# The head of a gated scan: small constants on another queue, one wait fewer, and products of ones ahead of the first chunk

## The edit

The four small loads are issued by ScalarE, on its own queue, with a semaphore of its own for the lower bound; SyncE issues its eight chunk loads in one run. ScalarE's first operation no longer waits for GpSimd's constants. VectorE computes `f_mul` and `f_add` as soon as the lower bound is there. TensorE runs 44 products of a 128x128 matrix of ones with itself into a bank that nothing reads, once GpSimd has written that matrix. TensorE's wait for `mark["hT"]` is moved from ahead of the first chunk to ahead of the first product that reads `turn_en`.

```diff
+        lb_in = sem("lb_in")
...
+        ONES_B = 3
+        WARM = 44
...
-            dve.wait_ge(const_in, 64)
-            dve.wait_ge(pool_c, POOL_CONST)
+            dve.wait_ge(lb_in, 16)
 
             link(v.tensor_scalar(f_mul[:, :], lb[:, :], -0.5, 0.5, ALU.mult, ALU.add))
             link(v.tensor_scalar(f_add[:, :], lb[:, :], 0.5, 0.5, ALU.mult, ALU.add))
             mark["f"] = count[0]
+            dve.wait_ge(const_in, 48)
+            dve.wait_ge(pool_c, POOL_CONST)
...
-            load_chunk(Index(0), CH)
-            sp.dma_start(lb[:, :], lower_bound.rearrange("(c p) -> p c", p=P),
-                         allow_slow_non_contiguous=True).then_inc(const_in, 16)
-            sp.dma_start(tau_s[:, :], tau.partition_broadcast(P)).then_inc(const_in, 16)
-            sp.dma_start(emb_s[:, :], emb).then_inc(const_in, 16)
-            sp.dma_start(wg_T[:, :, :], w_gate.rearrange("(c p) e -> p c e", p=P)).then_inc(const_in, 16)
-            for k in range(1, XS):
+            for k in range(XS):
                 load_chunk(Index(k), CH)
...
-            act.wait_ge(const_in, 64)
-            act.wait_ge(pool_c, POOL_CONST)
+            act.dma_start(lb[:, :], lower_bound.rearrange("(c p) -> p c", p=P),
+                          allow_slow_non_contiguous=True).then_inc(lb_in, 16)
+            act.dma_start(emb_s[:, :], emb).then_inc(const_in, 16)
+            act.dma_start(tau_s[:, :], tau.partition_broadcast(P)).then_inc(const_in, 16)
+            act.dma_start(wg_T[:, :, :], w_gate.rearrange("(c p) e -> p c e", p=P)).then_inc(const_in, 16)
+            act.wait_ge(const_in, 48)
...
+            pe.wait_ge(pool_c, ONES_B)
+            for _ in range(WARM):
+                mm(bank[6][:, 0:P], ones_b[:, :], ones_b[:, :], start=True, stop=True)
             pe.wait_ge(pool_c, POOL_CONST)
             pe.wait_ge(dve_c, mark["en"])
...
-            pe.wait_ge(dve_c, mark["hT"])
...
                 a_front(i, 1, nt)
+                if i.var is None and i.const == 1:
+                    pe.wait_ge(dve_c, mark["hT"])
                 if i.var is not None or i.const > 0:
                     a_back(i.plus(-1), 0, CH)
```

## What the kernel has to compute

```python
# x, f_logit: (2, 5056, 256); lower_bound: (256,)
sig = 1.0 / (1.0 + np.exp(-f_logit))
f = lower_bound + (1.0 - lower_bound) * sig
for t in range(S):
    h = f[:, t] * h + (1.0 - f[:, t]) * x[:, t]
    y[:, t] = h
# first layer: its expert is chosen by cosine with the embeddings
xn = y / (norm(y) + 1e-6);  en = emb / (norm(emb) + 1e-6)   # emb: (8, 256)
expert = argmax(xn @ en.T / tau)
# then relu(y @ w1[e]) @ w2[e] * gate, and a second layer of the same form,
# whose logits come from w_gate: (256, 8)
```

## Where the time went without the edit

| what | value |
| --- | --- |
| time, median of 3 runs | 1231.9 us (1231.66 to 1233.34) |
| span of the profiled execution | 1232.7 us |
| TensorE matmul busy | 1191.5 us (97%) |
| VectorE busy | 967.0 us (78%) |
| ScalarE busy | 817.9 us (66%) |
| GpSimd busy | 442.1 us (36%) |
| DMA | 284.35 MB, mean 231 GB/s |

### One profiled run, no edit

How to read it: one execution, slowest core, us unless ns; L and a number is a source line. 1 busy time by engine, 2 the same in 40 slices (tenths; PEclk the granted TensorE clock), 3 DMA queues, 4 the chain that set the end, 5 groups by cost and what they waited for, 6 DMA issues and landing times.

```text
span 1232.7 us, 27921 instructions
## 1 busy us (share of the span) xinstructions
PE 1191.5 (97%) x9799; PEld 1146.6 (93%) x9799; DVE 967.0 (78%) x1568; ACT 817.9 (66%) x1476; POOL 442.1 (36%) x436
## 2 busy tenths in 40 slices
PE   5998989999999999999999999999999999999997
PEld 5785559999999999999999999999999999999996
DVE  4887958888877777789877788987777777788885
ACT  4886657787766666656666666566666666677874
POOL 4986032323321211213221234334344453445431
PEclk9999999999999999999999999999999999999999
DMA  7999768888866667679677777656666666678780
GB/s 269 333 335 355 69 208 276 272 265 276 259 219 226 223 218 231 217 233 207 212 225 226 224 206 219 210 172 219 213 235 226 215 219 218 220 252 276 260 274 17
DMA packets 194898, 284.35 MB, mean 231 GB/s; under 512 B 39478, under 2 KB 155026, under 8 KB 194802
## 3 DMA queue, kind: packets, MB, share of 16 engines
q1 hardware_dynamic: 182418, 250.00, 65.2%
q0 software_dynamic: 12384, 33.10, 7.7%
HBM read 250.48 MB, written 33.49 MB: 230 GB/s over the span
## 4 chain that ended last, share of the span: by engine, by line
PE 82%; DVE 8%; issue 3%; ACT 2%; POOL 2%; DMA 1%; SPq 0%; ACTq 0%; POOLq 0%; DVEq 0%
PE back L1743 37%; PE bank L1722 33%; PE bank L1714 3%; PE bank L1691 3%; POOL fg L1165 1%; PE bank L1716 1%; PE bank L1550 1%; DVE w2l L491 1%; DVE w1l L483 1%; POOL norm L1175 1%; PE back L1563 1%; PE bank L1602 1%; DVE hl L900 1%; DVE gx L506 1%; ACT w1h L1313 1%
## 5 line engine op out<-in xcount | busy, mean ns | idle before, releaser
L1722 PE MATMUL bank<-xs,w1h 128*128 128x256 f32 x2496 | 463.1, 284 | 2.4 <-DVE h_sum L893 1.6
L1743 PE MATMUL back<-w2h,hh 128*128 128x264 f32 (+1 forms) x1376 | 392.9, 286 | 0.4 <-DVE hl L900 0.4
L1743 PE MATMUL back<-w2l,hh 128*128 128x264 f32 (+1 forms) x1376 | 389.9, 283 | 0.0
L1743 PE MATMUL back<-w2h,hl 128*128 128x264 f32 (+1 forms) x1376 | 388.6, 282 | 0.0
L1722 PEld LDWEIGHTS bank<-xs,w1h 128*128 128x128 f32 x2496 | 381.7, 188 | 5.3 <-issue 1.5
L1467 ACT ACTIVATE hh<-bank 128x512 fp32r<-128x512 f32 x312 | 186.5, 598 | 277.1 <-PE bank L1722 275.8
L1722 PE MATMUL bank<-xs,w1l 128*128 128x256 f32 x1248 | 348.8, 279 | 0.0
L900 DVE SCALAR_TENSOR_TENSOR hl<-bank,hh 128x512 fp32r<-128x512 f32 x312 | 215.3, 690 | 113.9 <-ACT hh L1467 111.6
L483 DVE TENSOR_TENSOR w1l<-w1raw,w1h 128x1024 fp32r<-128x1024 f32 x188 | 230.2, 1225 | 46.0 <-ACT w1h L1313 45.2
L1743 PEld LDWEIGHTS back<-w2h,hh 128*128 128x128 f32 x1376 | 259.5, 189 | 0.6 <-DVE hl L900 0.6
L1743 PEld LDWEIGHTS back<-w2l,hh 128*128 128x128 f32 x1376 | 259.9, 189 | 0.0
(11 more groups left out here) (219 smaller groups left out, 1202.8 us busy)
## 6 DMA issues: line engine op xcount, KB each, us to landing
w1raw<-in_moe_w SPq DMA_DIRECT2D x94, 1024.0 KB, 5.7
w2raw<-in_moe_w SPq DMA_DIRECT2D x94, 1024.0 KB, 5.7
rows_b<-yb SPq DMA_DIRECT2D x86, 128.0 KB, 2.6
rows_a<-h_rows SPq DMA_DIRECT2D x19, 516.0 KB, 4.2
xin<-in_x SPq DMA_DIRECT2D x19, 512.0 KB, 4.9
fin<-in_f_logit SPq DMA_DIRECT2D x19, 512.0 KB, 6.5
w_stage<-in_moe_w SPq DMA_DIRECT2D x12, 512.0 KB, 6.6
wgraw<-gates_d SPq DMA_DIRECT2D x46, 32.0 KB, 5.1
```

What stands on the lines that cost most here:

```text
L1722: ins = mm(bank[j % UB][:, f * GW:(f + 1) * GW], w[p][:, o:o + P], xs[:, p, a, c * GW:(c + 1) * GW], start=k == 0, stop=k == 3 * DC - 1)
L1743: ins = mm(bank[Y_BANK + rows_slot(i, t)][:, 0:n], a[:, j, o:o + P], w[p][:, 2 * j + f, 0:n], start=(j, f, k) == (0, 0, 0), stop=(j, f, k) ...
```

## Measured

New time over old: 1.0031, so close to no change.

The changed kernel takes 1236.6 us (median of 6 runs, 1234.9 to 1237.3), the kernel before 1233.1 us (6 runs, 1231.7 to 1233.7). The ratio is 1.0031 with a 95% interval of 1.0021 to 1.0041: slower by 0.31%, 2.6 to 5.1 us.

What follows compares the result with a forecast made beforehand. The prediction took latency to bound the kernel, the first transposes waiting on the last of four small loads. It summed 0.7 + 1.0 + 1.3 = 3.0 us, from 1231.9 to 1228.9 us, range 1225.5 to 1233.0.

Steps and rivals of the forecast that it cites:

- they may land 1 us sooner: Head of the kernel: the small loads, no longer queued behind chunk 0 and issued some 1 us earlier, gain 1.0 us.
- The rival in the prediction: Head: tiny packets each wait behind a 4 KB chunk packet, constants near 10.5, about 1234.5 us; slower by over 0.2% 0.12.
- the price of tiny packets: Kernel before, 5 to 7 us: DMA engines 70 to 90% busy yet moving only 54 and 41 GB/s.
- The removed wait: Head, before the chunk's first transposes: no longer waiting for the gate columns is worth about 0.7 us.
- The products of ones: TensorE before the first transposes: run while it would idle, they speed early transposes; 1.3 of a possible 2.4 us counted.
- that the products leave the engine at the faster rate: Condition on TensorE's gain: if so, first eight transposes save 0.9 us, some five next halves about 0.3 us each.
- What the head loses reaches the end: Later scan: its loop's waits are for other engines, none for a load, so the head's gain should reach the end.

## Looking back

### Why the prediction was wrong

**The main cause.** The kernel became slower because the last of the four small loads, issued on ScalarE's queue, shared the DMA engines with the loads of chunks 1 to 3, and landed at 11.3 us instead of 7.8 us. Everything of the scan's first chunk stands behind it. With these loads moved alone, and nothing else of the change made, the kernel took 1237.4 us against 1234.0 us before; with the rest of the change and the loads back on SyncE's queue it took 1232.7 us; and with the loads on ScalarE's queue but chunks 1 to 3 issued only after them, they landed by 6.75 us and the kernel took 1232.5 us.

**The step that failed: "they may land 1 us sooner".** The prediction counted the earlier issue of the small loads as a gain of 1.0 us. It was a loss of 3.5 us. On SyncE's queue they stood behind chunk 0 and ahead of chunk 1. On a second queue their 704 packets, 44 per engine on average, mixed with the chunks' 4 KB packets: the engines moved about 400 GB/s from 8 to 14 us, for chunks that nobody needed yet, and the last of the tiny loads that everybody needed landed 8.9 us after its issue. From 8 to 10 us its trace has exactly one small packet for one chunk packet, 212 and 212; with the loads moved alone it has 212 and 212 too, and in a second trace of the changed kernel 206 and 206. That makes 0.15 us for each pair on an engine. An estimate from it: the 416 small packets that were left after 6 us are 26 per engine, and 26 pairs take 3.9 us. With chunks 1 to 3 held back the same 416 packets were done in 2 us. The Trainium skill, "DMA: Bandwidth & Descriptors", section "Queues, rings and completion order", says that each DMA engine goes round the queues that have work and changes over at packet boundaries. The trace and the run with the chunks held back agree with turn-taking of this kind: the counts of the two queues are equal from 8 to 10 us. How many descriptors go in one turn no run here shows. The Trainium skill, "DMA: Bandwidth & Descriptors", section "Issuing engines are not separate DMA queues", says that the transfers interleave whichever engine starts them, and that starting them on several engines saves only the time it takes to start them. Here the last small load was issued 0.8 us earlier (at 2.35 and not 3.14 us) and landed 3.5 us later.

**The rival in the prediction was the truth.** It had the mechanism, about 40 packets per engine each waiting its turn, with the constants at 10.5 us, the first transposes at 13 and 1234.5 us; measured were 11.3, 13.8 and 1236.6. Its size was 0.8 us short at the head and its chance, 0.12 for slower, far too low. By the diff both queues have work from 1 us on, and nothing in it says that the small packets would go first.

**A row misread.** The prediction has the DMA engines 70 to 90% busy from 5 to 7 us in the kernel before, while they move 54 and 41 GB/s, and calls that the price of tiny packets. Over these two microseconds the row has 2 and 4 tenths, and from 5.7 to 6.3 us they did next to nothing. All 704 packets together took some 0.4 us of each engine in the changed kernel. The gain of 1.0 us doesn't rest on this reading, but the reading looks for the price in the wrong place: beside the chunks, the small packets were dear by the large ones that they waited for, and not by the time that they held an engine.

**The removed wait: right.** It was put at 0.7 us. With the small loads back on SyncE's queue the first transposes started at 10.16 us and not 11.09; 0.14 us of that are the loads, 0.79 us the removed wait. The kernel, which had the products of ones as well, was 1.3 us faster than the kernel before (interval of the ratio 0.9980 to 0.9999).

**The products of ones: 1.3 us forecast, none shown.** In the runs with the loads on SyncE's queue and with the chunks held back, the transposes still took 1.06 us in chunk 0. TensorE idled for 4.1 and 2.8 us between the last product and the first transpose of the embeddings, and 8.1 us in the changed kernel, where the granted clock was 0.50, that is 1.2 GHz, from 8 us on. The gain also had a condition, that the products leave the engine at the faster rate, and it was not always met. In the trace with the chunks held back, and in the second trace of the changed kernel, all 44 took 111 ns each on average and no microsecond of them shows a faster pace (12 a microsecond to the end, where the changed kernel's first trace goes from 12 to 18), so the engine was not at the faster rate even before it idled. Taking the products out changed the median from 1236.7 to 1237.5 us, with overlapping intervals. The Trainium skill, "TensorE: Matmul & The Clock Gate", section "What's actually happening", says that the slow clock is the default and that activity releases it; the changed kernel's first trace agrees in that the granted clock fell in the idle time behind the products. In its second trace the rows have 1.00 until 18 us, although the transposes took 1.06 us there.

**What the head loses reaches the end: right.** The first transposes were 2.71 us late, the twentieth `gx` product 2.07 us (61.35 against 59.28) and the fortieth and last 2.08 us (107.36 against 105.28). The spans differ by 1.9 us, the medians by 3.5 us in one comparison and 2.7 us in another. The 0.6 us won back came in chunk 1, from transposes that took 0.60 us and not 1.06. In the other traces too the scan ended about as much later or earlier as it started: 3.74 us late at the first transposes and 3.53 us at the last `gx` with the loads moved alone, 3.19 and 3.53 us in the second trace of the changed kernel, 0.93 and 0.87 us early with the loads back on SyncE's queue, 1.81 and 2.08 us early with the chunks held back.

### What to carry to other kernels

A queue of their own doesn't hurry small loads that the first work waits for: beside bulk loads on another queue one small packet went for each 4 KB packet here (8 to 10 us). Hold the bulk loads that aren't needed yet until the small ones have landed; that brought the last of them from 11.3 to 6.75 us. To issue the small loads ahead of everything on one queue would be another way, and no run tried it. Read a trough in GB/s together with the busy row: here the engines were less than half busy in it, so it was not the engines that were short. Activity that is put in to raise TensorE's clock and ends 2.8 to 8.1 us ahead of the work gave nothing that could be measured; whether it would help if it reached up to the work was not tried.

### What the runs showed that was not expected

- When TensorE comes up to speed, and whether it stays there, differs from trace to trace, even of one program. In both traces of the changed kernel four transposes first took at most 0.64 us 4.5 us after the first of them (18.27 against 13.80, 18.74 against 14.28); one of the two then fell back to 1.09 us and the other didn't. Without the products of ones it was 4.5 us too, and in the five other traces 9.6 us. What decides between them stays open.
- The 44 products of ones took 4.04, 4.40, 4.87 and 4.88 us in four traces: 4.87 us is 111 ns each, against 92 ns at 4.04. Both 4.04 and 4.88 us are the same program.
- A granted clock of 1.00 in the row of an early stretch doesn't mean a fast engine. The kernel before has 1.00 from 12 to 16 us, and four of its transposes took 1.06 us, as long as those with 0.50 in the row of the changed kernel. Stretch, length, TensorE busy, granted clock, DMA share and GB/s, first in the kernel before, then in the changed kernel:

```profile
12.00:16.00 4.00, 3.21 (x15) 1.00 0.79 301
```

```profile
8.00:13.40 5.40, 0.00 (x0) 0.50 1.03 411
13.40:18.00 4.60, 3.96 (x18) 0.50 0.21 78
```

- Later bulk loads did no harm at first. With chunks 1 to 3 issued from 6.80 us on and not from 3.58, the kernel was still 1.5 us faster than the kernel before.
